# M carried in the unused columns of the K and Q transposes, in a fused gated linear attention and two-MoE kernel

### What does this kernel compute?

```python
# attention, per batch and head; S_re, S_im are D x D, D = 48
mag = np.sqrt(a_re * a_re + a_im * a_im)
scale = np.minimum(mag, 0.999) / (mag + 1e-06)
a_re_n, a_im_n = (a_re * scale, a_im * scale)
for t in range(S):
    new_re = ar * S_re - ai * S_im
    new_im = ar * S_im + ai * S_re
    S_re, S_im = (new_re + kv, new_im)
    y[:, :, t] = np.einsum('bhd,bhde->bhe', q[:, :, t], S_re)
# first MoE layer, 3072 tokens: 384 -> 1536 -> 384
g = x @ w_gate
silu = g * (1.0 / (1.0 + np.exp(-g)))
x = silu * (x @ w_val) @ w_out
# second: 384 -> 768 -> 384
h = np.maximum(np.maximum(x @ w1, x @ w2), x @ w3)
return h @ w_out
```

### What was edited?

M rides along with K and Q. `k2` and `q2` get 128 columns for each of the 12 token places: 32 real and 32 imaginary parts of the first 32 features, then real and imaginary parts of the other 16 features in turn, and in the last 32 columns values of M: with K those of the first 32 features, with Q those of the other 16, each twice. A transpose has a 128-row output, of which rows 96 to 127 are M. T0 to T5 are left of the nine groups. ScalarE copies four pieces for each group (two faces, KT or QT, and MT); MT's rows 32 to 63 are made by a copy on VectorE (W). The score steps S0 to S7 are 0.4 places later.

```diff
-TR_BP, TR_PRE = 9, 10
-TR_K, TR_Y = 11, 14
-TR_SLOT = 8
+TURNS = 2 * J // 4
+TR_BP, TR_PRE = TURNS, TURNS + 1
+TR_K, TR_Y = TURNS + 2, TURNS + 5
+TR_SLOT = TURNS + 7
+LO, REST = slice(0, CG), slice(CG, D)
+ROWS_M = slice(E2, P)
...
-def score_steps(start, every):
+def score_steps(start, every, head):
...
-    steps += [(at[0] - 1.5, ("L", 0))]
+    steps += [(at[0] - head, ("L", 0))]
...
-    att = [(0.2 + 0.45 * i, ("T", i)) for i in range(9)]
-    att += [(1.6, "M"), (3.0, "B"), *score_steps(4.9, 1.9)]
-    att += [(20.8, ("K", 0)), (21.1, ("K", 1)), (21.5, ("K", 2)), (22.9, "U"), (24.8, ("Y", 0)), (25.4, ("Y", 1))]
-    att += [(3.2, "d6"), (4.0, "bp"), (13.2, "pre"), (13.6, "c0"), (15.2, "c1"), (16.8, "c2"),
+    att = [(at, ("T", i)) for i, at in enumerate((0.2, 0.6, 1.3, 2.0, 2.7, 3.4))]
+    att += [(2.25, "M"), (2.3, "W"), (4.6, "B"), *score_steps(5.3, 1.9, 2.9)]
+    att += [(21.1, ("K", 0)), (21.4, ("K", 1)), (21.8, ("K", 2)), (23.1, "U"), (24.8, ("Y", 0)), (25.4, ("Y", 1))]
+    att += [(4.0, "d6"), (3.9, "bp"), (13.0, "pre"), (13.4, "c0"), (15.0, "c1"), (16.6, "c2"),
...
-        q2, m2 = sb("q2", [P, J, 2, D]), sb("m2", [P, J, 2, D])
-        k2 = sb("k2", [P, J, 2, D])
+        q2, k2 = sb("q2", [P, J, P]), sb("k2", [P, J, P])
...
         def turn(eng, dst, src, un, done):
-            for c in range(2):
-                ins = eng.tensor_tensor(dst[:, :, c, :], src[:], un[:, c], ALU.mult)
+            plane = J * D
+            for at, n, cols in ((0, CG, [[CG, 2], [1, CG]]), (CG, D - CG, [[1, 2], [2, D - CG]])):
+                ins = eng.tensor_tensor(free(dst[:], 2 * at, [[P, J], *cols]), free(src[:], at, [[D, J], [0, 2], [1, n]]),
+                                        free(un, at, [[D, J], [plane, 2], [1, n]]), ALU.mult)
...
                     for jj in range(4):
-                        j = (i % 3) * 4 + jj
-                        src = (k2, m2, q2)[i // 3]
-                        src = src[:, j].rearrange("x c d -> x (c d)")
-                        last = nc.tensor.transpose(tr[i % 2][0:E2, jj * P:(jj + 1) * P], src, ident[:])
+                        last = nc.tensor.transpose(tr[tr_at(p, i)][:, jj * P:(jj + 1) * P],
+                                                   (k2, q2)[i // 3][:, i % 3 * 4 + jj], ident[:])
...
                     for face in range(FACES):
...
-                        ins = nc.scalar.copy(to, src)
+                        ins = nc.scalar.copy(tokens_by_face((KT, QT)[i // 3], face, i % 3 * 4),
+                                             turned(tr[tr_at(p, i)], face))
+                        ins = nc.scalar.copy(tokens_by_face(MT, face, i % 3 * 4, i // 3 * 2 * CG, CG),
+                                             turned(tr[tr_at(p, i)], face, E2, CG))
...
+                    nc.vector.scalar_tensor_tensor(out=k2[:, :, ROWS_M], in0=tmp[:, 0, :, LO], scalar=MAGMAX,
+                                                   in1=tmp[:, 1, :, LO], op0=ALU.min, op1=ALU.mult)
                     for c in range(2):
-                        ins = nc.vector.scalar_tensor_tensor(out=m2[:, :, c, :], in0=tmp[:, 0], scalar=MAGMAX,
-                                                             in1=tmp[:, 1], op0=ALU.min, op1=ALU.mult)
+                        ins = nc.vector.scalar_tensor_tensor(out=q2[:, :, E2 + c:P:2], in0=tmp[:, 0, :, REST],
+                                                             scalar=MAGMAX, in1=tmp[:, 1, :, REST], op0=ALU.min,
+                                                             op1=ALU.mult)
...
+                elif a == "W":
+                    for f in (1, 2):
+                        dve.wait_ge(tr_drained[tr_at(p, f)], tr_value(b, p, f))
+                    nc.vector.tensor_copy(MT[CG:2 * CG, :], MT[0:CG, :]).then_inc(m_doubled, 1)
...
                 elif a == "B":
-                    for g in (4, 5):
-                        dve.wait_ge(tr_drained[g % 2], tr_value(b, p, g))
+                    dve.wait_ge(m_doubled, per_slot(b, p, 1, 1))
+                    for f in (TURNS - 2, TURNS - 1):
+                        dve.wait_ge(tr_drained[tr_at(p, f)], tr_value(b, p, f))
```

More of the change, by code:

```diff
@@ L131, in early_slot @@
 def early_slot(p):
-    att = [(0.5 + 0.9 * i, ("T", i)) for i in range(9)]
-    att += [(3.6, "M"), (6.1, "B"), *((9.5 + 3.4 * (at - 9.5), a) for at, a in score_steps(9.5, 1.0))]
+    att = [(0.5 + 1.2 * i, ("T", i)) for i in range(TURNS)]
+    att += [(4.0, "M"), (4.1, "W"), (6.9, "B"), *((9.5 + 3.4 * (at - 9.5), a) for at, a in score_steps(9.5, 1.0, 1.5))]
     att += [(37.2, ("K", 0)), (37.3, ("K", 1)), (37.4, ("K", 2)), (38.5, "U"), (39.5, ("Y", 0)),
@@ L218, in program @@
         mk_built = sem("mk_built")
+        m_doubled = sem("m_doubled")
         mo_filled = [sem(f"mo_filled{i}") for i in range(4)]
@@ L239, in has @@
         def has(b, p, a):
-            norm = isinstance(a, str) and a not in ("M", "B", "X", "U")
+            norm = isinstance(a, str) and a not in ("M", "W", "B", "X", "U")
             return not (isinstance(b, int) and norm and p + (a in AHEAD) + 1 >= SLOTS)
@@ L265, in ended, with tr_at @@
             return isinstance(b, int) and b == B - 1 and (p, i) > (SLOTS - 1, TR_PRE)
+        def tr_at(p, i):
+            return (p * TR_SLOT + i) % 2 if p >= 0 else i - TR_BP
         def tr_value(b, p, i):
@@ L270, in tr_value @@
                 return 1
-            return b * (SLOTS * TR_SLOT) + (p * TR_SLOT + i // 2 + 2 - ended(b, p, i))
+            return b * (SLOTS * TR_SLOT // 2) + ((p * TR_SLOT + i + 2 - 2 * ended(b, p, i)) // 2 + 1)
         def sc_value(b, p, i):
@@ L290, in last_y @@
             for f in (TR_Y, TR_Y + 1):
-                eng.wait_ge(tr_filled[f % 2], tr_value(b, p - 1, f))
+                eng.wait_ge(tr_filled[tr_at(p - 1, f)], tr_value(b, p - 1, f))
         def free(ap, at, dims, lo=0, n=None):
@@ L319, in state_dims, with turned, tokens_by_face @@
             return slice(q * VPAD, q * VPAD + D)
+        def turned(bank, face, lo=0, n=E2):
+            return free(bank[:], face * HG, [[1, HG], [HQ, NB], [P, 4]], lo, n)
+        def tokens_by_face(dst, face, j0, lo=0, n=E2):
+            if face:
+                return free(dst[:], FW + UT - 1 - j0, [[UT, HG], [-J, NB], [-1, 4]], lo, n)
+            return free(dst[:], j0, [[UT, HG], [J, NB], [1, 4]], lo, n)
         def level_of(s):
@@ L408, in load_v @@
                     for f in (TR_Y, TR_Y + 1):
-                        sp.wait_ge(tr_filled[f % 2], tr_value(b, p - 1, f))
+                        sp.wait_ge(tr_filled[tr_at(p - 1, f)], tr_value(b, p - 1, f))
                         sp.sem_inc(sp_gate, 1)
@@ L492, in step @@
                     pe.wait_ge(local_ready, per_slot(b, p + 1, 1, 1))
-                    wait(pe, tr_drained[TR_BP % 2], tr_value(b, p, TR_BP) - 1)
+                    wait(pe, tr_drained[tr_at(p, TR_BP)], tr_value(b, p, TR_BP) - 1)
                     nc.tensor.sem_inc(pe_gate, 1)
                     for plane in range(2):
-                        last = nc.tensor.transpose(tr[TR_BP % 2][0:D, plane * P:(plane + 1) * P],
+                        last = nc.tensor.transpose(tr[tr_at(p, TR_BP)][0:D, plane * P:(plane + 1) * P],
                                                         un_of(b, p + 1)[:, plane, J - 1, :],
                                                    ident[:])
-                    last.then_inc(tr_filled[TR_BP % 2], 1)
+                    last.then_inc(tr_filled[tr_at(p, TR_BP)], 1)
                 elif a == "pre":
                     pe.wait_ge(bp_ready, per_slot(b, p + 1, 1, 1))
-                    wait(pe, tr_drained[TR_PRE % 2], tr_value(b, p, TR_PRE) - 1)
+                    wait(pe, tr_drained[tr_at(p, TR_PRE)], tr_value(b, p, TR_PRE) - 1)
                     nc.tensor.sem_inc(pe_gate, 1)
                     for plane in range(2):
-                        last = nc.tensor.transpose(tr[TR_PRE % 2][:, plane * D:(plane + 1) * D],
+                        last = nc.tensor.transpose(tr[tr_at(p, TR_PRE)][:, plane * D:(plane + 1) * D],
                                                    bp[:, quad_of(p + 1), plane, 0:P], ident[0:D, 0:D])
-                    last.then_inc(tr_filled[TR_PRE % 2], 1)
+                    last.then_inc(tr_filled[tr_at(p, TR_PRE)], 1)
                 elif a[0] == "T":
@@ L511, in step @@
                         pe.wait_ge(k_rot, per_slot(b, p, 1, 1))
-                    if i == 3:
                         pe.wait_ge(m_ready, per_slot(b, p, 1, 1))
-                    if i == 6:
+                    if i == TURNS // 2:
                         pe.wait_ge(q_rot, per_slot(b, p, 1, 1))
-                    wait(pe, tr_drained[i % 2], tr_value(b, p, i) - 1)
+                    wait(pe, tr_drained[tr_at(p, i)], tr_value(b, p, i) - 1)
                     for jj in range(4):
-                        j = (i % 3) * 4 + jj
-                        src = (k2, m2, q2)[i // 3]
-                        src = src[:, j].rearrange("x c d -> x (c d)")
```

(60 more changed lines are left out.)

22 lines of the change are left out of this document (7 added, 15 removed).

### What does the profiler show before the change?

How to read it: one execution, slowest core, us unless ns; L and a number is a source line. 1 busy time by engine, 2 the same in 40 slices (tenths; PEclk the granted TensorE clock), 3 DMA queues, 4 the chain that set the end, 5 groups by cost and what they waited for, 6 DMA issues and landing times.

```text
span 1401.3 us, 30908 instructions
## 1 busy us (share of the span) xinstructions
PE 1272.9 (91%) x12320; PEld 812.2 (58%) x12320; DVE 783.2 (56%) x1189; ACT 490.1 (35%) x1040; POOL 529.9 (38%) x720
## 2 busy tenths in 40 slices
PE   0476689999999999999999999999999999999998
PEld 0375546656565556656565556656565566665555
DVE  7877666664757646664757646564757555341101
ACT  2433334434342434434342434334343342321100
POOL 3505072643545443643545353643555452000000
PEclk9987789999999999999999999999999999999999
DMA  3940101101010201101010201110010100000000
GB/s 85 224 143 24 40 14 37 17 29 33 2 44 2 53 20 36 17 24 38 2 43 2 53 19 38 16 35 27 2 43 2 49 13 1 10 1 18 1 0 18
DMA packets 55552, 44.63 MB, mean 32 GB/s; under 512 B 39904, under 2 KB 45280, under 8 KB 55392
## 3 DMA queue, kind: packets, MB, share of 16 engines
q1 hardware_dynamic: 51936, 37.76, 10.7%
q10 hardware_dynamic: 3456, 4.72, 0.9%
HBM read 37.75 MB, written 7.08 MB: 32 GB/s over the span
## 4 chain that ended last, share of the span: by engine, by line
PE 76%; DVE 9%; POOL 6%; issue 4%; ACT 3%; DMA 2%; SPq 0%; DVEq 0%; ACTq 0%; POOLq 0%
PE mo L459 27%; PE mo L466 14%; PE mo L473 14%; PE mo L480 7%; PE tr L521 3%; PE sc L554 3%; POOL chain_tmp L332 2%; PE mo L488 2%; DMA un<-in_a_im_dram 2%; PE sc L583 2%; PE sc L560 1%; POOL q L369 1%; PE sc L547 1%; POOL un L333 1%; PE tr L603 1%
## 5 line engine op out<-in xcount | busy, mean ns | idle before, releaser
L473 PE MATMUL mo<-x2T,w_sb 128*128 128x384 f32 x864 | 298.4, 494 | 4.7 <-ACT x2T L658 4.7
L473 PEld LDWEIGHTS mo<-x2T,w_sb 128*128 128x128 f32 x864 | 157.9, 190 | 107.3 <-ACT x2T L658 7.1
L459 PE MATMUL mo<-xT,wg_sb 128*128 128x384 f32 x576 | 207.7, 498 | 0.0
L459 PE MATMUL mo<-xT,wv_sb 128*128 128x384 f32 x576 | 205.8, 494 | 0.0
L466 PE MATMUL mo<-h,wo_sb 128*128 128x384 f32 x576 | 198.5, 490 | 0.0
L890 DVE TENSOR_TENSOR QT<-QT,MB 96x768 f32<-96x768 f32 x96 | 100.5, 1046 | 85.9 <-PE sc L554 52.6
L459 PEld LDWEIGHTS mo<-xT,wg_sb 128*128 128x128 f32 x576 | 107.2, 193 | 66.1 <-issue 2.4
L466 PEld LDWEIGHTS mo<-h,wo_sb 128*128 128x128 f32 x576 | 105.0, 190 | 63.5 <-issue 1.4
L459 PEld LDWEIGHTS mo<-xT,wv_sb 128*128 128x128 f32 x576 | 104.4, 190 | 61.2
L762 ACT COPY MK<-KT 96x768 f32<-96x768 f32 x80 | 74.0, 925 | 182.7 <-DVE KT L880 182.5
L880 DVE TENSOR_TENSOR KT<-KT,MB 96x768 f32<-96x768 f32 x96 | 118.4, 1234 | 1.6 <-DVE h L861 1.5
(11 more groups left out here) (133 smaller groups left out, 1753.5 us busy)
## 6 DMA issues: line engine op xcount, KB each, us to landing
kn<-in_k_dram SPq DMA_DIRECT2D x16, 288.0 KB, 4.4
qn<-in_q_dram SPq DMA_DIRECT2D x16, 288.0 KB, 4.4
out_dram<-x2T ACTq DMA_DIRECT2D x24, 192.0 KB, 1.9
un<-in_a_re_dram SPq DMA_DIRECT2D x15, 288.0 KB, 3.1
un<-in_a_im_dram SPq DMA_DIRECT2D x15, 288.0 KB, 3.3
w_sb<-in_moe_w_dram SPq DMA_DIRECT2D x3, 1152.0 KB, 16.0
v_turned<-in_v_dram SPq DMA_DIRECT2D x8, 288.0 KB
wo_sb<-in_moe_w_out_dram SPq DMA_DIRECT2D x1, 2304.0 KB, 22.8
```

Source lines behind the costliest of these rows:

```text
L459: last = nc.tensor.matmul(mo[bank][:, 0:TOK], w[:, c, g * P:(g + 1) * P], xT[:, c, :], start=c == 0, stop=c == KM - 1)
L473: last = nc.tensor.matmul(mo[bank][:, 0:TOK], w3_sb[i][:, c, g * P:(g + 1) * P], x2T[:, c, :], start=c == 0, stop=c == KM - 1)
```

### How fast was the old version?

| what | before |
|---|---|
| median of 3 | 1402.88 us (1402.06 to 1403.19) |
| profiled execution, its own time | 1403.09 us |
| its span | 1401.3 us |
| TensorE matmul busy | 1272.9 us, 91% |
| TensorE weight load busy | 812.2 us, 58% |
| VectorE busy | 783.2 us, 56% |
| ScalarE busy | 490.1 us, 35% |
| GpSimd busy | 529.9 us, 38% |
| mean granted TensorE clock | 0.978 |
| chain that ended last | TensorE 76%, VectorE 9%, GpSimd 6%, issue 4%, ScalarE 3%, DMA 2% |

### What did the forecast say?

TensorE was taken as the bound once the MoE matmuls run. 18 us from transposes plus 10 from waits minus 6 charged gave 22 us less, a little less for safety: 1383 us, range 1373 to 1396.

### Faster or slower?

New time over old: 1.0086, so slower.

The changed kernel takes 1415.56 us (median of four executions, 1410.88 to 1416.29), against 1402.47 us for the kernel before, now also of four: the ratio is 1.0086, with a 95% interval of 1.0063 to 1.0108. It is slower, by 13 us, where 20 us less had been forecast. The profiled execution took 1410.88 us, the fastest of the four, so its rows show a little less than the median lost.

A forecast was written before the change was run, and what follows sets the result against it.

The forecast's parts named there:

- TensorE is the bound beside the MoE: In 14 of 16 attention slots, MoE matmuls fill TensorE and attention's small groups are slotted between them in fixed order.
- three transpose groups less are worth 18 us: TensorE's transposes: three of nine groups go, 0.44 us each, 1.3 us per slot, 18 us over 14 slots.
- Nothing is expected from the first two slots: First two attention slots: the chain of waits runs over GpSimd, VectorE and filler work, so no gain.
- Wider spacing removes most of the waits between the transposes, up to 10 us: Waits for ScalarE's copies, 0.7 us per slot: one group per 1.8 us instead of 1.3 saves up to 10 us.
- The last copy ends about 12 us after the first transpose, just in time for score step 0 at 13: ScalarE's 24 copies per slot, 1.5 us per group: the last ends about 12 us on, before score step 0.
- VectorE's copy of 1536 elements costs 1.5 us and has room: Added 1536-wide VectorE copy: 1.5 us, judged by 728 ns for the 768-wide one; VectorE has room.
- I charge 0.4 us per slot: B (about 3 us) and Q update (2.0 us) end about when score step 1 wants Q; 6 us charged in all.
- The strongest way to the other side: ScalarE's doubled group makes B and Q 2.5 us late at score step 1, against 2.0 saved: 1410 us; slower 0.07.

### Why was the prediction wrong?

**The main cause.** The change lets M leave with the last transposes, so the product chain B on VectorE, which used to run in the middle of them, starts behind them, and there GpSimd's scan (of the block phases of the next slot) runs beside it. ScalarE, which now empties M with 12 copies of 32 rows a slot instead of 6 of 96, holds B back as well: B starts 11.9 to 17.4 us after the first transpose, and 9.7 to 12.1 us without these copies. B takes 4.9 to 5.1 us and not 2.9 to 3.7, the Q update behind it up to 2.83 us, and TensorE waits for that update at the second score step (step 1): 18.3 us in twelve slots, none before. Moving only B behind the transposes, in the kernel before, cost 23 us (1402.69 to 1425.75). Leaving only GpSimd's scan out of the changed kernel took the wait away and gave 28 us (1415.56 to 1387.55), while the same omission in the kernel before gave nothing (ratio 1.0004). Leaving only ScalarE's copies of M out of the changed kernel also took the wait away, and most of the waits between the transposes, and gave 41 us (1374.68). So the wait needs both, a late B and the scan beside it. Against that the rest of the change earns 10 us: the whole of it took 1415.56 us, B's move alone 1425.75.

Point by point:

- *TensorE is the bound beside the MoE, and three transpose groups less are worth 18 us.* Held as a price: transposes with 128 weight columns ran at 0.109 us each, as those with 96 did, and with ScalarE's copies of M left out the kernel took 1374.7 us, 29 us less than before. The new waits took more than this back.
- *Nothing is expected from the first two slots.* In the profiled executions they gave 3 to 4 us: the first matmul of the second MoE began at 275.9 us, and at 279.8 before. With other changes made to the changed kernel it began at 276.6 to 279.1, so how much of this is the change's own is open.
- *Wider spacing removes most of the waits between the transposes, up to 10 us.* Wrong, and the sign too: they went from 7.6 to 15.7 us (200 to 1240 us). A group needs 1.53 us of ScalarE, four copies at a pitch of 0.38. Between the groups come the copy of K into MK (1.18) and, in every second slot, an activation (0.49) with its table load (1.28), which the prediction did not set against its 1.8 us per group; only the slots with the table load had these waits. The 3.9 us read before the K transposes were also two waits of about 2 us and not a part of every slot. This step missed by 18 us in sum, but alone it would not have left the range: with the scan left out these waits stayed, and the kernel took 1387.6 us.
- *The last copy ends about 12 us after the first transpose, just in time for score step 0 at 13.* Right in the slots without a table load (11.8 us). In the others it ended at 14.4 us (667.14 less 652.78), in two at over 17: the count forward left out the table load, and that ScalarE starts 1.4 us behind the first transpose. Score step 0 was late there too, at 15.2 us or more, so no wait showed.
- *VectorE's copy of 1536 elements costs 1.5 us and has room.* It took 0.95 us, and no wait is put down to it.
- *B takes about 3 us and the Q update 2.0; I charge 0.4 us per slot.* The step that failed, and the one that put the time outside the range. B's duration was read where the scan does not run, and used where it does: it became 4.9 to 5.1 us. The Q update had run beside the scan before too, and its mean rose only from 2.04 to 2.20, but it took 2.75 to 2.83 in four slots. The charge of 6 us for 14 slots should have been 18.3 us of waits in twelve of them, up to 2.85 us in one, and about 1.6 us more at the low clock after each of two.
- *The strongest way to the other side: B and the Q update 2.5 us late in every slot, 1410 us.* The late B and Q update named there came, against a chance of 0.07 for any slower time. They came in six slots with waits of 1.7 to 2.85 us and in six with 0.2 to 0.9 us; ScalarE's doubled group, blamed there, was only a part of it, and the contention was not in the prediction at all. With the copies of M on VectorE, ScalarE was relieved, B still took 4.8 us, and the kernel took 1388.4 us; with the score steps one place later it took 1397.8 us, the wait at step 1 being 3.1 us.

On such contention the Trainium skill, "SBUF — State Buffer", section "Who interferes with whom", has this rule: a VectorE instruction with two SBUF inputs contends with a GpSimd instruction that reads SBUF, and whichever is second is blocked until the first has finished. The trace fits it. The link of B that is 24 elements wide took 1169 ns beside the scan, and 179 ns where no scan ran. In one slot it began at 670.86 us, 0.02 us behind a GpSimd instruction of 1.15 us, and ended 0.04 us behind it. That blocking is the mechanism no run here shows by itself; what the runs show is that B is slow with the scan and not without it.

What stays open: how the 13 us divide between contention and lateness has no single answer, as removing either one frees step 1. Why the Q update took 2.8 us in four slots and 1.8 in eight beside the same scan was not tested. And the three executions of the changed kernel at 1415 to 1416 us have no trace, so it is likely but was not seen that they hold more stretches at the low clock than the profiled one of 1411 us (their mean granted clock was 0.972 or 0.973, the profiled one's 0.976).

### What carries over to other kernels?

When a change makes an input whole later, follow everything that hangs on it to its new place, and take its durations from rows where the same neighbours run: here a small VectorE operation that takes 0.2 us alone took 1.2 us beside GpSimd. Removing work from the bound engine pays only if what feeds its next step moves forward by as much; here the transposes became 1.3 us shorter in a slot, and the input of score step 1 came up to 2.85 us too late. Data that shares a buffer with others, as M now does with K and Q, is also whole only with the last of them and waits behind their copies.

### What did the runs show of the hardware?

- A ScalarE copy out of PSUM of 256 elements a partition took 366 ns on 32 partitions, and on 96 partitions 375 ns before and 368 ns after: here, splitting a copy by rows doubled its cost.
- A transpose cost 0.109 us with 96 and with 128 weight columns (0.87 us for eight), while its record says 273 to 276 ns.
- A TensorE wait of 2.83 us was followed by a granted clock of 0.62 over the next 4 us and 1.6 us of loss in one slot, and by a clock of 1.00 in another slot with a wait of 2.82 us.
- The serial links of B (seven of them, 2.88 us without the scan beside them) took 4.95 us beside GpSimd's scan; the loss sat in single links, the one of 24 elements going from 179 to 1169 ns.
